# Output product of a channel unit: one wait for four lo parts, or one wait for each block

**Profiler page.** The page is one execution under the profiler, slowest core; times in us unless marked ns, Lnnn a source line. Parts: engine busy times, 40 slices in busy tenths (PEclk is TensorE's granted clock), DMA queues, the critical chain, the costliest instruction groups (busy, mean ns, idle before and its releaser), DMA issues.

```text
span 699.5 us, 14189 instructions
## 1 busy us (share of the span) xinstructions
PE 663.9 (95%) x4096; PEld 589.5 (84%) x4096; DVE 413.5 (59%) x992; ACT 290.2 (41%) x759; POOL 255.2 (36%) x327
## 2 busy tenths in 40 slices
PE   3999999999936999999999999999999999999996
PEld 2888888888835888888888888889989999999995
DVE  2676777767516545464546445786984575576560
ACT  3766666676514323232323232443432442343331
POOL 3645454554302222221212121136553554445321
PEclk9999999999969999999999999999999999999999
DMA  5546556574330112332233223633152201211111
GB/s 174 179 155 211 163 194 193 167 231 154 94 115 24 54 49 87 116 110 56 79 117 108 60 75 120 197 106 105 35 163 76 90 32 61 90 48 42 46 45 46
DMA packets 60021, 74.60 MB, mean 107 GB/s; under 512 B 4176, under 2 KB 41040, under 8 KB 59984
## 3 DMA queue, kind: packets, MB, share of 16 engines
q1 hardware_dynamic: 59984, 74.15, 33.3%
HBM read 48.97 MB, written 25.17 MB: 106 GB/s over the span
## 4 chain that ended last, share of the span: by engine, by line
PE 67%; issue 2%; DVE 1%; DMA 1%; ACT 1%; POOL 0%; POOLq 0%; SPq 0%; DVEq 0%; ACTq 0%
PE acc L1357 29%; PE ps_p L1406 17%; PE ps_o L1445 10%; PE ps_th L1346 10%; PE ps_x L1335 2%; DMA x_res<-xT_scratch 1%; POOL g_lo L1034 0%; DVE k_big L1189 0%; DVE xT_lo L1178 0%; DVE k_big L1184 0%; ACT xT_raw L1061 0%; POOLq L742 0%; ACT xT_hi L1063 0%; DVE k_int L1187 0%; DVE u_sb L1224 0%
## 5 line engine op out<-in xcount | busy, mean ns | idle before, releaser
L1002 POOL TENSOR_TENSOR z_lo<-z_raw,z_hi 128x512 fp32r<-128x512 f32 x48 | 62.6, 1325 | 216.1 <-ACT z_hi L1076 216.1
L1357 PE MATMUL acc<-w2h,z_hi 128*128 128x512 f32 (+1 forms) x384 | 131.2, 342 | 0.0
L1357 PE MATMUL acc<-w2h,z_lo 128*128 128x512 f32 (+1 forms) x384 | 129.3, 337 | 0.0
L1357 PE MATMUL acc<-w2l,z_hi 128*128 128x512 f32 (+1 forms) x384 | 129.3, 337 | 0.0
L277 ACT ACTIVATE probs<-masked,neg_max 128x260 f32<-128x260 f32 (+1 forms) x192 | 92.7, 484 | 59.2 <-DVE neg_max L326 58.9
L326 DVE CUSTOM_DVE_ANT_0 masked<-ps_s,mask 128x260 f32<-128x260 f32 (+1 forms) x192 | 69.4, 403 | 54.6 <-PE ps_s L401 50.7
L1357 PEld LDWEIGHTS acc<-w2h,z_lo 128*128 128x128 f32 x384 | 72.8, 190 | 8.0
L1357 PEld LDWEIGHTS acc<-w2l,z_hi 128*128 128x128 f32 x384 | 72.9, 190 | 7.8
L1357 PEld LDWEIGHTS acc<-w2h,z_hi 128*128 128x128 f32 x384 | 72.9, 190 | 7.8
L1178 DVE TENSOR_TENSOR xT_lo<-ps_x,xT_hi 128x512 fp32r<-128x512 f32 x24 | 16.6, 690 | 94.9 <-ACT xT_hi L1063 94.9
L443 PE MATMUL ps_o<-v_sb,probsT 128*128 128x64 f32 x384 | 66.4, 268 | 0.0
(11 more groups left out here) (93 smaller groups left out, 1464.8 us busy)
## 6 DMA issues: line engine op xcount, KB each, us to landing
k_sb<-kT SPq DMA_DIRECT2D x16, 396.0 KB, 5.1
q_sb<-qT SPq DMA_DIRECT2D x16, 384.0 KB, 4.7
v_sb<-vP SPq DMA_DIRECT2D x16, 384.0 KB, 3.4
x_scratch<-x_sb SPq DMA_DIRECT2D x16, 384.0 KB, 4.2
x_nat<-x_scratch SPq DMA_DIRECT2D x24, 256.0 KB, 2.8
xT_scratch<-xT_raw SPq DMA_DIRECT2D x24, 256.0 KB, 2.2
x_res<-xT_scratch SPq DMA_DIRECT2D x24, 256.0 KB, 3.0
uT_scratch<-u_sb SPq DMA_DIRECT2D x24, 256.0 KB, 2.7
```

The costliest lines, as they stand in the source:

```text
L1002: nc.gpsimd.tensor_tensor(z_lo[s % ZR][:, part, :], z_raw[:, part, :], z_hi[s % ZR][:, part, :].bitcast(F32), ALU.subtract).then_inc(z_lo_ ...
L1357: last = nc.tensor.matmul(bank, l, r, start=first and s == 0 and m == 0 and a == 0, stop=s == T - 1 and m == 1 and a == 2, skip_group_chec ...
```

**Timings so far.**

| what | value |
|---|---|
| time, median of 3 runs | 700.52 us |
| profiled execution, its own time | 701.32 us |
| its span in the trace | 699.5 us |
| PE busy | 663.9 us (95%) |
| DVE, ACT, POOL busy | 59%, 41%, 36% |
| granted TensorE clock, mean | 0.985 of full speed |
| PE idle from 510 us on, for `g_lo` (L1034) | 2.3 us, once |
| PE idle from 510 us on, for `m_raw` (L1253) | 1.07 us, once, before 513.83 us; next matmuls 0.33 to 0.44 us |

**Task.**

```python
def _moe_ref(x, w_theta, w_tok_r, w_tok_i, w_ch):
    ...
    u = x + y
    return (u + np.maximum(u @ w_ch, 0.0)).astype(np.float32)

def _moe2_ref(x, w_val, conv_w, w_out):
    B, S, D = x.shape          # 4, 768, 512
    K = conv_w.shape[0]        # 5
    xp = np.concatenate([np.zeros((B, K - 1, D), dtype=np.float32), x], axis=1)
    gate_pre = np.zeros((B, S, D), dtype=np.float32)
    for k in range(K):
        gate_pre += conv_w[k][None, None, :] * xp[:, k:k + S, :]
    gate = 1.0 / (1.0 + np.exp(-gate_pre))
    val = x @ w_val
    return (gate * val @ w_out).astype(np.float32)
```

**Change tried.** The wait for the lo parts of the unit moves from ahead of the three output tiles to the first tile's loop over channel blocks. There block `kk` waits for `kk + 1` lo parts. Tiles 1 and 2 have no wait of their own for them, as before. All other instructions stay.

```diff
                 if first_unit(n):
                     pe.wait_ge(w3_lo_done, 3 * CB)
                     pe.wait_ge(u_done, T * (B + 1))
-                pe.wait_ge(g_lo_done, CB * n + CB)
                 for j in range(UT):
                     wait_count(pe, o_evac, UT * n + max(j - 1, 0))
                     bank = ps_o[(UT * c + j) % 2]
                     for kk in range(CB):
+                        if j == 0:
+                            pe.wait_ge(g_lo_done, CB * n + kk + 1)
                         g = (g_hi[:, kk, j * P:(j + 1) * P], g_lo[:, kk, j * P:(j + 1) * P])
                         for a, (l, r) in enumerate(split_passes(g, (w_hi[2][:, kk, :], w_lo[2][:, kk, :]))):
                             last = nc.tensor.matmul(bank[:], l, r, start=kk == 0 and a == 0,
```

**Forecast.** TensorE was taken to bound the kernel in the channel units. Work moved into the last unit's gap (2.05 us) plus the clock (1.75 us) gave 3.8 us, 700.5 - 3.8 = 696.7 us, range 696.0 to 698.8 us.

**Effect.** About level: a run takes 0.42% less time than it did.

The kernel after the change takes 697.31 us (median of 6 executions, 696.31 to 698.18 us); the kernel before takes 700.37 us over its 6 (699.53 to 701.42 us). The ratio is 0.9958, with a 95% interval from 0.9943 to 0.9974: faster by 3.06 us, and by between 1.8 and 4.0 us going by the interval (0.0026 and 0.0057 of 700.37 us). The profiled execution took 696.31 us, its span is 694.5 us. Of the 31 executions of the kernel before that ran beside the experiments, two (844.8 and 960.4 us, at mean clocks of 0.748 and 0.655) are left out as slow ones.

A forecast was written before the change was run, and what follows sets the result against it.

The forecast's parts named there:

- Only the last unit pays for the wait: Output groups of the channel units: only the last has no next-unit products before its wait, leaving TensorE idle 2.26 us.
- Nine matmuls go into the gap, 2.05 us: Last unit: matmuls of blocks 0 to 2 fill the idle time, 9 x 0.228 = 2.05 us, leaving some 0.2 us idle.
- The three more waits in each unit cost nothing: Output groups of all 8 units: 24 added waits, already satisfied, open no gap between matmuls, as in the 8.20 us groups.
- the rival of 0.3 us each: Each of 24 added waits drains TensorE 0.3 us: 7.2 us lost, 703.9 us; slower by over 0.2% given 0.02.
- The idle stretch brings the clock down, and without it 1.75 us more are won: Last unit's 36 output matmuls: 10.08 us after the idle stretch instead of 8.20; of 1.88 us more, 1.75 counted as gain.
- The clock term: Second term, last unit's output matmuls: with only 0.2 us idle the granted clock should not fall, gaining 1.75 us.
- the clock still falls: Case for the last unit: the clock falls despite the filled gap, only the 2.05 us term is left, about 698.5 us.

**Why the prediction was right, and where its sum was too large.**

**Where the time went.** The main cause of the gain is work moved into the last unit's gap. Before, TensorE sat idle for 2.26 us there, waiting for the fourth lo part; after, nine output matmuls run in that time and 0.21 us of idle time is left. The tail, from the start of the last unit but one's output group to the last matmul, shows it free of everything ahead of it:

| kernel traced | idle in the last unit, us | tail, us |
|---|---|---|
| before, traced for the prediction (clock falls at the end) | 2.26 | 28.90 |
| before, two more traces (clock stays up) | 2.26 | 27.32 and 27.33 |
| before, gap filled with nine unused matmuls | 0.20 | 27.32 |
| three output matmuls ahead of the wait | 1.56 | 26.62 |
| whole change | 0.21 | 25.28 |
| change in the last unit alone | 0.21 | 25.29 |
| change in the seven other units alone (clock falls at the end) | 2.26 | 28.94 |

With the clock up, the change takes 27.32 - 25.28 = 2.04 us off the tail, and with three matmuls instead of nine 27.32 - 26.62 = 0.70 us. That is 0.23 us for each matmul moved.

**"Only the last unit pays for the wait."** Right. With the split in the other seven units alone the kernel took 700.39 us, no measurable change from the 700.59 us of before in the same comparison; with the split in the last unit alone it took 698.86 us, ratio 0.9971 (0.9960 to 0.9982), and had the tail of the whole change.

**"Nine matmuls go into the gap, 2.05 us."** Right, 2.04 us measured, and the forecast 0.2 us of idle time was 0.21 us.

**"The three more waits in each unit cost nothing", against the rival of 0.3 us each.** Right: output groups of 8.20 us with one wait and with four, and no measurable time lost with the split in seven units alone.

**"The idle stretch brings the clock down, and without it 1.75 us more are won."** This is the term that was mis-sized, in two ways. In the trace it was read from, the fall was worth 28.90 - 27.32 = 1.58 us: with the clock up, the output group behind the wait takes 8.51 us, 0.31 us more than the 8.20 us of a group without a wait, where the prediction allowed 0.13 us. And the prediction charged the term to every execution, while the runs show that many don't pay it. Four traces have the 2.26 us of idle time (three of the unchanged kernel, one with the split in the other seven units alone): the clock fell in two of them. With the gap filled by unused matmuls, in whose trace the clock stayed up, the time was 700.27 us, ratio 0.9993 (0.9980 to 1.0006), so 0.3 us less by the medians and at most 1.4 us by the interval, instead of 1.6 us.

That the idle time brings the fall about is supported by counts and not by one trace. The mean granted clock was at its highest level (0.987 or 0.988) in 3 of the 39 executions with 2.26 us of idle time, and in 14 of the 36 with at most 1.6 us (ten executions each of three kernels, and the six of the change). No trace of the latter kind has a fall at the end.

How often it is paid can be estimated from the mean granted clock of each execution. One fall of 3.4 us at half speed takes 1.7 us of 700 us, or 0.0025, off the mean. In the 30 executions of the kernels with at most 1.6 us of idle time left in the last unit, the mean was 0.988 in 10 and 0.984 or 0.985 in 20; the lower value is put down to a fall twice as long at the start of the token stage, at about 216 us, as the one trace of these kernels with a mean of 0.985 has it. If that share of two thirds holds for the kernel before too, then 19 of its 29 had the long fall. Its means were 0.988 three times (neither the long fall nor one at the end), 0.985 23 times (one of the two) and 0.983 three times (both). Of the 29, then, 29 - 3 = 26 had at least one; 26 - 19 = 7 had the fall at the end alone, and the three at 0.983 had it too: about 10 of 29. With the ten executions of the kernel with the split in the other seven units alone, all at 0.985, it is about 13 of 39, the same third. The clock term is then 0.34 x 1.58 = 0.5 us on average and the whole gain an estimated 2.04 + 0.5 = 2.6 us. Both measured gains agree with it within their intervals: 3.06 us (1.8 to 4.0) for the change, 1.7 us by the medians and 1.3 to 2.8 us by the interval for the change in the last unit alone. This share is an estimate; the four traces, two with the fall and two without, are what was seen.

So 696.7 us was 0.6 us too low against a measured 697.31 us, inside the range of 696.0 to 698.8 us. The range was wide enough because it had the case "the clock still falls" in it, at 698.5 us. That the sum came so close is in part luck. It had a gain of 3.8 us, and the estimate from the traces and the mean clocks is 2.6 us; the measured 3.06 us lies above that by chance. A median of six executions can move by as much, as their starts vary by a good part of a microsecond (the `x_res` transfer in the chain took 4.08 us in one trace and 3.37 us in another). With the 1.7 to 2.0 us that the change in the last unit alone gained, 700.5 us would have become 698.5 to 698.8 us, at the edge of the range.

The Trainium skill, in "TensorE: Matmul & The Clock Gate", Part 1, gives a start-to-start of 426.7 ns for a matmul of 512 columns at the slow level and 215.7 ns at the fast one. This case's traces agree on the slow level (two output matmuls of the kernel before start at 687.92 and 688.35 us, 0.43 us apart) and show 0.228 us on the fast one (8.20 us for 36), slightly more than the page's figure. The same part says that the number of slow matmuls at the start of one kernel varies from run to run. Behind a gap the traces here show the same: 0, 0 and 8 or so slow output matmuls in three executions of one kernel.

**What stays open.** Why one execution's clock falls after 2.26 us of idle time and another's doesn't was not found. That the long fall at 216 us and the fall at the end seldom come together (a mean of 0.983 in only 3 of 29) is seen, not explained. After 1.56 us of idle time the one trace showed no fall; whether that holds in every execution wasn't tried. That a mean of 0.985 with little idle time at the end always means the long fall at 216 us rests on one trace of such a kernel.

**What to carry to other kernels.**

Split a wait for several blocks only where the chain of waits shows the engine idle on it: here that is one unit of eight, and the satisfied waits between matmuls cost nothing that could be measured (8.20 us a group with one and with four). The gain is the work that fits into the gap, counted in matmuls; add a gain of the granted clock only after more than one trace, or the mean clocks of several executions, say how often the clock really falls there. A measure between two points close to the change (here a tail of 25 to 29 us) told apart, with one trace each, what medians with intervals 2 us wide could not; it still needs traces with the same clock, as the tail of one and the same kernel was 27.3 us in two traces and 28.9 us in a third.

**What the runs showed of the hardware that was not expected.**

- The granted clock of one and the same program is not the same in every execution. After 2.26 us of idle TensorE, preceded by more than 170 us with no gap, it fell in one trace of the kernel before (0.95 from 684 to 688 us, 0.63 from 688 to 692 us: 4 x (0.05 + 0.37) = 1.7 us of lost clock, which is some 3.4 us at half speed, 1.2 GHz) and stayed at full speed (2.4 GHz, 1.00 in both windows) in two.
- The fall did not come with the gap but behind it: in that trace TensorE started again at 686.30 us, its first six matmuls began 0.22 to 0.33 us apart, and only from 687.92 us on they began 0.43 us apart.
- After a gap of 4.4 us at the start of the token stage the clock was down in all eight traces, but the clock lost there was 1.7 us in six and 3.4 us in two (granted clock in the three windows from 216 to 228 us: 0.99, 0.58, 1.00 against 0.87, 0.50, 0.78).
- The mean clock of an execution counts these falls: 0.988, 0.985 and 0.983 in the executions of the kernel before, with medians of 699.87, 700.59 and 701.93 us.
